# The 64-row query tile of each batch with its eight heads folded onto both halves of the partitions

## What was changed

In the last tile of each batch only 64 query rows are used. Heads 0 to 3 now lie on partitions 0 to 63 and heads 4 to 7 on partitions 64 to 127 of one score part of four column blocks of 72 keys. That tile has one score part of four matmuls in place of two parts of two, one `shift` in place of two, an exponential, sum and scaling half as wide, and four transposes of probabilities in place of eight, whose result one wider copy spreads to the eight heads. Its query transposes use 64 rows. The parts of a batch are counted to nine in place of ten.

```diff
 SLOTS = 13
 POINTS = 2
 UNITS = PAIRS // 2
+REST = TILES[-1][1]
+PARTS = 2 * NT - 1
 STAGES = 5
 
 NE, FE = 8, 1024
...
 
     def wait(self, eng, n):
         eng.wait_ge(self.sem, n + self.credit)
+
+
+def part_of(i, half=0):
+
+
+    return PARTS * (i // NT) + 2 * (i % NT) + half
+
+
+def heads_of(t):
+
+    return VH if t == NT - 1 else HEADS
 
 
 def slot_of(f):
...
 
 
             def score_bank(u):
-                return (p_s, p_h[0], p_h[1])[u % 3] if u < 2 * NT else p_s
+                return (p_s, p_h[0], p_h[1])[u % 3] if u < PARTS else p_s
 
             def query_bank(i):
                 return p_y[:, (0, 1, 2, 0, 0)[i], :] if i < NT else p_x[:]
...
                 def transpose_q(n, t):
                     i = n * NT + t
                     pe.wait_ge(q_in[i % Q_RING], 16 * (i // Q_RING + 1))
+                    w = TILES[t][1]
                     for gg in range(PAIRS):
-                        last = nc.tensor.transpose(query_bank(i)[:, gg * P:(gg + 1) * P], q_rows[i % Q_RING][:, gg * P:(gg + 1) * P],
-                                                   ident[:])
+                        last = nc.tensor.transpose(query_bank(i)[:, gg * P:gg * P + w], q_rows[i % Q_RING][0:w, gg * P:(gg + 1) * P],
+                                                   ident[0:w, 0:w])
                     last.then_inc(qT_ready, 1)
 
-                def scores(n, t, half):
+                def scores(n, t, half=0):
                     i = n * NT + t
                     pe.wait_ge(k_blk_ready, n + 1)
                     pe.wait_ge(qT_copied, i + 1)
+                    part = part_of(i, half)
                     if n == 0:
-                        after(pe, shifted, 2 * i + half - 2)
+                        after(pe, shifted, part - 2)
                     else:
-                        pe.wait_ge(shifted, 2 * i + half)
-                    bank = score_bank(2 * i + half)
+                        pe.wait_ge(shifted, part)
+                    bank = score_bank(part)
                     for u in range(2):
-                        last = nc.tensor.matmul(bank[:, u * 2 * KEYS:(u + 1) * 2 * KEYS], qT[i % 2][:, 2 * half + u, :],
-                                                k_blk[:, 2 * half + u, :], start=True, stop=True)
+                        if t < NT - 1:
+                            last = nc.tensor.matmul(bank[:, u * 2 * KEYS:(u + 1) * 2 * KEYS], qT[i % 2][:, 2 * half + u, :],
+                                                    k_blk[:, 2 * half + u, :], start=True, stop=True)
+                        else:
+                            for e in range(2):
+                                last = nc.tensor.matmul(bank[e * REST:(e + 1) * REST, u * 2 * KEYS:(u + 1) * 2 * KEYS],
+                                                        qT[i % 2][:, 2 * e + u, 0:REST], k_blk[:, 2 * e + u, :], start=True, stop=True)
                     last.then_inc(s_ready, 1)
 
-                def transpose_probs(n, t, half):
+                def transpose_probs(n, t, half=0):
                     i = n * NT + t
                     pe.wait_ge(probs_ready, i + 1)
-                    after(pe, pT_copied, 2 * i + half - (i < 3))
+                    after(pe, pT_copied, part_of(i, half) - (i < 3))
                     for u in range(VH):
                         last = nc.tensor.transpose(probs_bank(i, half)[0:KEYS, u * P:(u + 1) * P], probs[i % P_RING][:, half * VH + u, :], ident[:])
                     last.then_inc(pT_ready, 1)
...
                 def values(tau, u):
 
                     n, t = divmod(tau, 3)
-                    pe.wait_ge(pT_copied, 2 * (n * NT + (1, 2, 4)[t]) + 2)
+                    pe.wait_ge(pT_copied, part_of(n * NT + (2, 3, 5)[t]))
                     pe.wait_ge(v_summed, value_turn(n, u))
                     if n == 0 and u == 1:
                         pe.wait_ge(v_first, 3)
...
                         transpose_q(1, 2)
                     if p in (8, 9):
                         scores(1, 1, p - 8)
-                        transpose_probs(0, 4, p - 8)
+                    if p == 8:
+                        transpose_probs(0, 4)
                     if p in (10, 11):
                         scores(1, 2, p - 10)
                     if p == 10:
...
                         pe.wait_ge(qT_copied, NT + 4)
                         transpose_q(1, 4)
                     if p in (14, 15):
-                        scores(1, 4, p - 14)
                         if p == 14:
+                            scores(1, 4)
                             pe.wait_ge(qT_copied, NT + 5)
                         values(2, p - 14)
                     if p in (16, 17):
...
                         if p == 3 and more:
                             scores(m1, 3, 1)
                         if p == 4 and more:
-                            scores(m1, 4, 0)
+                            scores(m1, 4)
                         if p == 5:
-                            transpose_probs(n, 4, 0)
-                            if more:
-                                scores(m1, 4, 1)
+                            transpose_probs(n, 4)
                     if t == 2:
-                        if p == 0:
-                            transpose_probs(n, 4, 1)
                         if p in (2, 3):
                             values(tau, p - 2)
                         if p == 5 and more:
...
                 transpose_probs(0, 2, 1)
                 values(0, 0)
                 values(0, 1)
-                scores(0, 4, 0)
+                scores(0, 4)
                 values(1, 0)
                 values(1, 1)
-                scores(0, 4, 1)
 
                 for b in range(NB):
                     cols = slice((b % 2) * BT, (b % 2 + 1) * BT)
...
             def _(act):
                 def block_keys(n):
                     act.wait_ge(keys_ready, n + 1)
-                    after(act, s_ready, 2 * NT * n)
+                    after(act, s_ready, part_of(n * NT))
                     if n == 0:
                         act.wait_ge(zeroed, 1)
                     view = p_x[:, 0:PAIRS * KEYS].rearrange("p (g j) -> p g j", j=KEYS)
...
                 def copy_qT(n, t):
                     i = n * NT + t
                     act.wait_ge(qT_ready, i + 1)
-                    after(act, s_ready, 2 * (i - 2) + 2)
-                    nc.scalar.activation(qT[i % 2][:], query_bank(i).rearrange("p (g s) -> p g s", s=P), ACT.Copy
+                    if i > 1:
+                        act.wait_ge(s_ready, part_of(i - 1))
+                    w = TILES[t][1]
+                    nc.scalar.activation(qT[i % 2][:, :, 0:w], query_bank(i).rearrange("p (g s) -> p g s", s=P)[:, :, 0:w], ACT.Copy
                                          ).then_inc(qT_copied, 1)
 
                 def exp(n, t):
                     i = n * NT + t
-                    act.wait_ge(shifted, 2 * i + 2)
-                    nc.scalar.activation(probs[i % P_RING][:], probs[i % P_RING][:], ACT.Exp, scale=HD ** -0.5 / POOL).then_inc(exped, 1)
-
-                def copy_pT(n, t, half):
+                    act.wait_ge(shifted, part_of(i + 1))
+                    pr = probs[i % P_RING][:, 0:heads_of(t), :]
+                    nc.scalar.activation(pr, pr, ACT.Exp, scale=HD ** -0.5 / POOL).then_inc(exped, 1)
+
+                def copy_pT(n, t, half=0):
                     i = n * NT + t
-                    w = TILES[t][1]
                     c0 = (0, P, 2 * P, 0, P)[t]
-                    act.wait_ge(pT_ready, 2 * i + half + 1)
+                    act.wait_ge(pT_ready, part_of(i, half) + 1)
                     if half == 0 and t in (0, 3):
                         after(act, x_ready, 3 * UNITS * n + (UNITS if t == 3 else 0))
-                    nc.scalar.activation(probsT[:, half * VH:(half + 1) * VH, c0:c0 + w],
-                                         probs_bank(i, half)[0:KEYS].rearrange("p (h s) -> p h s", s=P)[:, :, 0:w], ACT.Copy).then_inc(pT_copied, 1)
+                    bank = probs_bank(i, half)[0:KEYS]
+                    if t < NT - 1:
+                        nc.scalar.activation(probsT[:, half * VH:(half + 1) * VH, c0:c0 + P], bank.rearrange("p (h s) -> p h s", s=P), ACT.Copy
+                                             ).then_inc(pT_copied, 1)
+                    else:
+                        nc.scalar.activation(probsT[:, :, c0:c0 + REST].rearrange("p (e h) s -> p h e s", e=2),
+                                             bank.rearrange("p (h e s) -> p h e s", e=2, s=REST), ACT.Copy).then_inc(pT_copied, 1)
 
                 def high_x(tau, u):
                     r = tau % 4
...
                         copy_qT(1, 3)
                         exp(1, 0)
                         exp(1, 1)
-                    if p in (8, 9):
-                        copy_pT(0, 4, p - 8)
+                    if p == 8:
+                        copy_pT(0, 4)
                     if p == 12:
                         copy_qT(1, 4)
```

(33 more changed lines are left out.)

## The computation

```python
# attention: 8 batches, 8 heads, 576 queries, head size 64; keys and values
# are averaged over groups of 8, so 72 keys remain
k_p = k.reshape(B, H, Sp, pool, D).mean(axis=3)
v_p = v.reshape(B, H, Sp, pool, D).mean(axis=3)
scores = scale * np.matmul(q, k_p.transpose(0, 1, 3, 2))
scores = scores - np.max(scores, axis=-1, keepdims=True)
attn = np.exp(scores)
attn = attn / (np.sum(attn, axis=-1, keepdims=True) + 1e-09)
return np.matmul(attn, v_p).astype(np.float32)
...
# then, over 4608 tokens of width 512
h = x @ w_in                      # to 2048
g = h * (1.0 / (1.0 + np.exp(-h)))
x = g @ w_out
...
# then routing: tokens with x @ w_skip > 0 go to one of 8 experts (argmax)
h = np.maximum(xc[mask] @ w1[e], 0.0)
y[mask] = gate_w[mask, None] * (h @ w2[e])
```

## Where the time went without the edit

| what | value |
|---|---|
| median of 3 runs | 1399.7 us (1397.86 to 1400.16) |
| the profiled execution's own time | 1398.68 us |
| its span | 1396.9 us |
| TensorE busy | 1325.7 us, 95% |
| VectorE (DVE) busy | 738.3 us, 53% |
| ScalarE (ACT) busy | 503.1 us, 36% |
| GpSimd (POOL) busy | 239.7 us, 17% |
| share of the chain that ended last | PE 84%, DVE 8%, ACT 3% |

### Profiler output for the unedited kernel

One profiled execution on the slowest core, in us unless ns is written; L12 is line 12 of the kernel. 1 busy time (PEld: TensorE's weight loads), 2 busy tenths in 40 slices (PEclk: granted clock), 3 DMA queues, 4 the chain that ended last, 5 costly groups with the idle time before them and its releaser, 6 DMA issues.

```text
span 1396.9 us, 20292 instructions
## 1 busy us (share of the span) xinstructions
PE 1325.7 (95%) x7016; PEld 1144.6 (82%) x7016; DVE 738.3 (53%) x1764; ACT 503.1 (36%) x960; POOL 239.7 (17%) x214
## 2 busy tenths in 40 slices
PE   4689999999999999999999999999868999999997
PEld 4668888888888899999999999999757888888776
DVE  6756465554541135556765557765867222222843
ACT  3445455453553332222222222222446222232733
POOL 5634453412320110000000000000100000000000
PEclk9799999999999999999999999999979999999999
DMA  8626646444412373320222311221478111111721
GB/s 221 167 63 190 161 125 168 134 129 136 123 54 90 107 267 132 114 81 24 89 91 102 114 73 55 91 94 69 151 254 313 45 46 40 44 40 44 281 82 40
DMA packets 136033, 162.22 MB, mean 116 GB/s; under 512 B 45042, under 2 KB 90098, under 8 KB 135952
## 3 DMA queue, kind: packets, MB, share of 16 engines
q1 hardware_dynamic: 130112, 147.63, 33.5%
q0 software_dynamic: 5120, 12.19, 2.3%
q10 hardware_dynamic: 720, 1.35, 0.3%
HBM read 109.05 MB, written 56.98 MB: 119 GB/s over the span
## 4 chain that ended last, share of the span: by engine, by line
PE 84%; DVE 8%; ACT 3%; issue 2%; DMA 1%; DVEq 0%; POOL 0%; ACTq 0%; SPq 0%; POOLq 0%
PE p_h L745 28%; PE p_y L775 27%; PE pe_y L1692 9%; PE pe_h L1681 9%; DVE e L278 3%; PE p_s L587 3%; PE p_x L612 2%; PE p_t L596 2%; PE pe_hT L1673 2%; PE p_x L573 1%; PE pe_xT L1662 1%; DVE total L1183 1%; DMA raw_first<-in_k 1%; DVE raw L1151 1%; ACT probs L915 0%
## 5 line engine op out<-in xcount | busy, mean ns | idle before, releaser
L745 PE MATMUL p_h<-x_hi,win_hi 128*128 128x384 f32 x768 | 266.3, 347 | 7.0 <-DVE probs L1176 7.0
L1199 DVE TENSOR_TENSOR g_lo<-g_full,g_hi 128x384 fp32r<-128x384 f32 x192 | 118.7, 619 | 276.7 <-ACT g_hi L1038 276.7
L745 PE MATMUL p_h<-x_hi,win_lo 128*128 128x384 f32 x768 | 260.1, 339 | 0.0
L745 PE MATMUL p_h<-x_lo,win_hi 128*128 128x384 f32 x768 | 259.4, 338 | 0.0
L1036 ACT ACTIVATE g_full<-p_h 128x384 f32<-128x384 f32 x192 | 94.1, 490 | 407.8 <-PE p_h L745 407.5
L775 PE MATMUL p_y<-wout_hi,g_hi 128*128 128x512 f32 x576 | 231.9, 403 | 0.0
L775 PE MATMUL p_y<-wout_hi,g_lo 128*128 128x512 f32 x576 | 227.5, 395 | 0.0
L775 PE MATMUL p_y<-wout_lo,g_hi 128*128 128x512 f32 x576 | 226.9, 394 | 0.0
L1289 DVE CUSTOM_DVE_ANT_0 product<-rows,w_score 128x512 f32<-128x512 f32 x297 | 186.7, 686 | 0.0
L1692 PE MATMUL pe_y<-e,hT 128*128 128x512 f32 x672 | 170.1, 402 | 4.7 <-DVE hT L1773 4.7
L1681 PE MATMUL pe_h<-e,exT 128*128 128x512 f32 x672 | 169.9, 402 | 1.5 <-DVE exT L1758 1.5
(11 more groups left out here) (165 smaller groups left out, 1435.0 us busy)
## 6 DMA issues: line engine op xcount, KB each, us to landing
e_raw<-in_moe_w SPq DMA_DIRECT2D x64, 512.0 KB, 5.3
xT_hi<-x_hi SPq DMA_DIRECT2D x24, 384.0 KB, 3.4
xT_lo<-x_lo SPq DMA_DIRECT2D x24, 384.0 KB, 4.3
y_half<-y_sb SPq DMA_DIRECT2D x12, 768.0 KB, 5.1
x_hi<-xT_hi SPq DMA_DIRECT2D x12, 768.0 KB, 6.0
x_lo<-xT_lo SPq DMA_DIRECT2D x12, 768.0 KB, 7.5
rows<-y_half SPq DMA_DIRECT2D x12, 768.0 KB, 4.5
out<-rows SPq DMA_DIRECT2D x12, 768.0 KB, 3.5
```

The costliest lines, as they stand in the source:

```text
L745: last = nc.tensor.matmul(p_h[s % 2][:, 0:BT], win[pw][:, slot, ch * P:(ch + 1) * P], x[px][:, ch, cols], start=ch == 0 and i == 0, stop=c ...
L1199: nc.vector.tensor_tensor(g[s % G_RING][1][:], g_full[s % 2][:], g[s % G_RING][0][:].bitcast(F32), ALU.subtract).then_inc(g_lo_done, 1)
```

## Expected

The prediction took TensorE to bound the kernel where the change acts, busy 55.00 of 55 us. Gains of 2.8 + 0.6 + 0.3 + 1.3 = 5.0 us gave 1394.7 us, range 1390.0 to 1398.5.

## Timing with the edit

New time over old: 0.9944, so faster.

The changed kernel takes 1391.29 us (median of 5 runs, 1389.78 to 1391.74) where the kernel before takes 1399.7 us (5 runs, 1396.83 to 1400.16). The ratio is 0.9944, with a 95% interval from 0.9929 to 0.9958: 8.4 us faster. The prediction had forecast a gain of 5.0 us, with a range of 1390.0 to 1398.5 us.

The account below looks back on a forecast made before the run.

Parts of the forecast that it names:

- Four transposes of probabilities fewer: TensorE, saturated stretch: one block of four leaves per batch, 0.36 to 0.44 us, seven batches, about 2.8 us gained.
- The second score block: TensorE, last tile: its 0.40 us goes but its passes return in the first block; net 0.1 us a batch, 0.6 us.
- The case against the change: Score matmuls with 64-wide weights: each pass taking twice its 0.10 us would cost 0.8 us a batch, giving 1401 us.
- Work taken off DVE, ACT and GpSimd earns nothing: Saturated stretch: TensorE sets the time, so fewer or narrower reduce, subtract, exp, sum and scaling gain nothing.
- Narrower query transposes: TensorE, last tile of each batch: narrower transposes may gain 0.3 us in all.
- The opening: Before about 110 us, TensorE waits for DVE: a 1.2 us block and one DVE pair go, 1.3 us gained.
- The wait of 3.45 us for DVE: Opening, batch 1's last tile: value matmuls replace the second score part and still wait for DVE, so most stays.

## Review

### Why the prediction was right in direction and too small

The time fell by 8.4 us, to 1391.3 us, where 5.0 us had been forecast. The main cause: TensorE, which is busy for 55.00 of 55 us in the stage where the change acts, lost two blocks of work per batch and took up almost nothing for them, together 5.95 us. These are two parts of like size.

- **Four transposes of probabilities fewer.** The prediction gave 2.8 us for this (0.36 to 0.44 us in seven batches). That was right: it measured 3.03 us, in each batch 0.35 us for the block and 0.08 us by which the next matmuls start more slowly behind it. With the block alone put back, unread, the kernel took 1394.65 us, and its trace had 3.01 us more in just those seven places.

- **The second score block.** This is the term that was mis-sized: the prediction let its passes return at nearly their price in the first block and counted 0.1 us of net gain per batch, 0.6 us in all. It measured 0.49 us per batch, 2.92 us. With weights of 64 columns the first matmul writes output partitions 0 to 63 and the second 64 to 127, and the two run at once: eight passes take 0.59 us, and the whole piece from the values ahead to the matmul behind takes the same 1.30 us as four full passes did. With all four matmuls sent to partitions 0 to 63, the same eight passes took 1.07 us and the kernel 1393.58 us. Putting all matmuls of one half before those of the other changed only 0.05 us per block. The Trainium skill, TensorEngine Tiling (Array Packing), section When to Use Tiling, names two-fold column tiling for a left operand with at most 64 free columns. The same page of the Trainium skill, section Theoretical Speedup, gives up to 2 times for it. The runs agree, with 1.07 to 0.59 us, 1.8 times. The case against the change, that such passes take twice as long, did not occur. It could have been ruled out from the trace before: the value matmuls, also 64 columns wide and writing the two halves in turn, did eight passes over 192 columns in 0.80 us (118.92 to 119.72), 0.10 us each, no more than a full score pass over 144 columns (four in 0.40 us, 122.84 to 123.24).

- **Work taken off DVE, ACT and GpSimd earns nothing.** This step was wrong. TensorE, busy for nearly all of this stage, still waited once per batch for the folded keys (DVE adds up the keys of each group, TensorE then transposes the sums): before the change the key transposes at 142.45 us came 1.64 us behind the start of the block ahead of them, after it 1.01 us, and over five batches 2.19 us of such time went. Only part of the cause is shown. With exponential and sum at full width again nothing came back (1390.31 us), so their width is not the reason. With GpSimd's scaling at full width as well, 0.84 us of the 2.19 us came back: GpSimd's multiply then takes 2.02 us in place of 1.56, and the add of the key fold that DVE does meanwhile takes 1.52 us in place of 1.04, ending 0.54 us behind the multiply in either case. The Trainium skill, GPSIMD Engine Reference, section 1 Specifications, says that GpSimd shares its SBUF interfaces with VectorE and contends with DVE instructions with two SBUF inputs. The add has two such inputs, and the durations agree.

- **The rest of that wait, about 1.4 us,** no run isolated. The two traces offer a reason. ACT used to copy a second part of transposed probabilities just ahead of the activation that the chain to the keys goes through, and had to wait for the second transposes for it. Timeline of ACT in the kernel before, then after:

```profile
126.05 0.38 ACT L924 ACTIVATE probsT<-p_t 72x256 f32<-72x256 f32 x1 [1.58 <-PE p_t L596]
126.33 0.48 ACT L1036 ACTIVATE g_full<-p_h 128x384 f32<-128x384 f32 x1
```

```profile
124.44 0.49 ACT L1057 ACTIVATE g_full<-p_h 128x384 f32<-128x384 f32 x1 [0.47 <-PE p_h L762]
```

  Before, the activation starts 0.56 us behind the start of the next `down` matmuls on TensorE (125.77 us), after, 0.20 us behind it (124.24 us). Less the 0.08 us by which those matmuls now get going faster this is 0.28 us per batch. From the activation to the first add of the key fold goes the same time in both traces, 11.84 and 11.78 us, so what is won at the activation reaches the keys. The 0.28 us are about what the run with exponential, sum and scaling all at full width leaves unexplained, 0.25 to 0.26 us in four of the five batches. The transposes themselves are not it, since putting them back without the copy left the wait as it was. That the copy is it was not tried by itself.

- **Narrower query transposes.** The prediction counted 0.3 us of gain; they cost 0.76 us, 0.13 us in each of six batches, from the score block ahead to the matmul behind (0.98 in place of 0.85 us). With 128 rows again this stretch is back at 0.85 us in all six. The four transposes themselves are shorter; the time is lost at the changes of shape around them.

- **The opening.** The prediction counted 1.3 us. The two traces differ by 0.83 us there, but that this is the change's doing is not shown, since two runs whose openings have the same instructions differ by 0.65 us at the same point. The wait of 3.45 us for DVE became one of 3.98 us at the value matmuls in the same place, as the prediction said it mostly would.

Behind the opening the forecast was 3.7 us, and the traces measure 7.4 us. The passes that came free (2.3 us more than forecast), the key wait (2.2 us) and the transposes of probabilities (0.2 us) outweigh the error the other way at the query transposes (1.1 us). That the time still lies in the stated range is due to the width of the range; neither the key wait nor a loss at the query transposes was in the reckoning.

### What to carry to other kernels

Where TensorE is full, count the blocks in its queue, and before pricing matmuls with at most 64 output partitions look in the trace whether two such matmuls on the two halves already run at once: then the second one can be nearly free, and here the order in which they were issued hardly mattered. An engine that is busy nearly all of the time can still have one wait per round: find it in the list of waits and ask what ends it, down to an instruction on another engine that only makes the awaited one slower. A narrower shape is not a gain by itself, if it stands alone between full-width work.

### What the runs showed of the hardware

The change between full-width work and narrow shapes costs TensorE time at both ends: between full score matmuls and full `down` matmuls four 64x64 transposes took 0.13 us longer in the queue than four of 128x128. They began 0.59 us behind the start of the score block in place of 0.49, and the `down` matmul came 0.39 us behind their start in place of 0.36, although they themselves took 0.46 us in place of 0.60.

The opening differs from run to run of kernels that do not differ there, by the clock that TensorE is granted after its waits. With the transposes put back, behind the same wait for DVE as in the changed kernel (1.95 and 1.94 us), one step of twelve `up` matmuls took 3.59 us in place of 2.18 us. Timeline of TensorE in that run and its busy time and clock in the stretch, then the same of the changed kernel:

```profile
102.33 1.02 PE L603 MATMUL p_s<-k_blk,qT 128*128 128x144 f32 x4 [1.95 <-DVE probs L1206]
102.98 0.69 PE L770 MATMUL p_h<-x_hi,win_hi 128*128 128x384 f32 x1
103.47 0.52 PE L770 MATMUL p_h<-x_lo,win_hi 128*128 128x384 f32 x1
...
106.57 0.60 PE L616 MATMUL p_t<-ident,probs 128*72 128x128 f32 x4
...
102.00:107.00 5.00, 4.67 (x20) 4.64 (x21) 2.09 (x6) 0.00 (x0) 1.67 (x2) 0.66 0.67 179
```

```profile
101.86 0.73 PE L603 MATMUL p_s<-k_blk,qT 128*128 128x144 f32 x4 [1.94 <-DVE probs L1198]
...
102.60 0.34 PE L762 MATMUL p_h<-x_lo,win_hi 128*128 128x384 f32 x1
...
104.51 0.60 PE L616 MATMUL p_t<-ident,probs 128*72 128x128 f32 x4
...
102.00:105.00 3.00, 3.00 (x21) 2.94 (x22) 1.51 (x5) 0.00 (x0) 1.19 (x2) 1.00 0.65 160
```

The mean granted clock of that stretch is 0.66 of full speed, against 1.00 in the changed kernel's, so part of it ran at the lower of the two levels, 1.2 GHz, where a matmul over 384 columns takes 0.52 us in place of 0.34. TensorE had waited as long just before in either run, and in only one of them did the clock fall. That is 1.4 us that the edit has nothing to do with, and it is why the edits were judged by the blocks that they touch and not by the whole time alone.
